# Attention in one core: three roundings moved from GpSimd to ScalarE, GpSimd's order changed, coefficients spread over three steps

## The chip, the cores and the metric

One of the eight cores of a Trainium2 chip runs the whole program. The metric is device time in microseconds (us) of one execution. The engines are TensorE (PE in the profile), VectorE (DVE), ScalarE (ACT), GpSimd (POOL) and SyncE (SP), which here only issues DMAs.

## The reference

Three layers follow each other: an attention with a memory term, a gated MLP, and a mixture of eight experts. The change lies in the first:

```
q, k, v: (4, 8, 576, 64) float32            # B, H, S, D: 32 heads
a     = softmax(q k^T / sqrt(D), causal)     # with 1e-9 added to the sum
local = a v
phi(x) = elu(x) + 1
mem   = (phi(q) M_prev) / (phi(q) z_prev + 1e-6)
g     = sigmoid(beta)
out   = g * mem + (1 - g) * local
```

## The kernel before

**Tiling.** Heads are taken in 16 pairs (n). q and k of a pair lie as 128 rows (two heads of 64) by 576 columns. A head has five query tiles (NT = 5), four of 128 rows and one of 64, so a pair has ten steps g and the stage 160. Tile i of a head is multiplied with the keys up to its diagonal.

**Two parts of each number.** To keep float32 accuracy each operand is split into a high part, rounded to the matmul's format (qH, kH, phiH, v_hl, pTH), and a low part, the difference (qL, kL, phiL, pTL). `split_qk`, `split_v` and `split_phi` on GpSimd make both: a cast, then a subtraction. kL is the last of `split_qk`.

**Stacking.** SyncE's queue then copies the parts within on-chip memory, so that high and low parts lie above each other in 128 rows: twelve DMAs a pair for q and k (`stack_qk`, lines 172 and 173), four for phi (`stack_phi`). Its order in a pair is stack_qk(n+1), load_qk(n+2), stack_phi(n+1), load_v(n+2), a chunk of the gated MLP's weights, store_x(n-1). load_qk waits for the splits and for phi, as q_raw and k_raw have one buffer each. The stacked tiles have two.

**A step.** TensorE runs at step g the score tile g (lines 325 to 336; the first of a pair waits for all twelve stacks), the transposes of the probabilities of tile g-2 (346), and the value product of tile g-4 (360 to 369). VectorE runs row_max(g) (479, 482), low_probs(g-3) (492, writes pTL) and gather_out(g-5) (501). ScalarE runs exponent(g) (407, 410) and high_probs(g-2) (420, writes pTH). Into these queues other work is put by hand at chosen steps of the ten: on ScalarE scale_k (389, scales k_raw once k has landed) at step 0, phi_negative (394) at 1, phi_exponent (398) at 2, high_gv (424) at 5; on VectorE phi_sum (469) at step 4.

**Coefficients.** When a head's five output tiles are gathered, `coefficients` on VectorE forms the denominators (509), their reciprocals (512) and the products with the gates (516), all at the first step of the head after next. GpSimd's `finish_head` waits for them and mixes the two parts (284, 286, 289). A wait in the middle of an engine's queue holds all that is behind it.

**GpSimd's order** in iteration n is finish_head(2n-2), split_qk(n+1), split_v(n+1), finish_head(2n-1), split_phi(n+1), split_gv (294).

Of the kernel before, what the change touches and what calls it, by code (L numbers as in the profile page):

```python
# [12 lines left out]
P = 128  # L13
# [30 lines left out]
def attention_program(nc, sh, gv_chunks, q_pairs, k_pairs, v_pairs, mz_pairs, beta, rms_g, x_dram):  # L44
# [14 lines left out]
    with ExitStack() as ctx:  # L59
# [53 lines left out]
        phi_exp = sem("phi_exp")  # L113
        phi_ready = sem("phi_ready")
        split_chain = sem("split_chain")
        phi_high = sem("phi_high")
        qk_split = sem("qk_split")
        v_split = sem("v_split")
# [104 lines left out]
        @block.gpsimd  # L223
        def _(pool):
            pool.dma_start(gtmp[:, :], bass.AP(beta.tensor, 0, [[0, P], [0, B], [1, H]])
                           ).then_inc(beta_loaded, 16)
            pool.memset(ident[:, :], 0.0).then_inc(consts_ready, 1)
            pool.memset(causal_bf[:, :], 0.0).then_inc(consts_ready, 1)
            pool.wait_ge(consts_ready, 2)
            pool.affine_select(out=ident[:, :], in_=ident[:, :], compare_op=ALU.not_equal, fill=1.0,  # L230
                               base=0, pattern=[[-1, P]], channel_multiplier=1).then_inc(consts_ready, 1)

            pool.affine_select(out=causal_bf[:, :], in_=causal_bf[:, :], compare_op=ALU.is_ge, fill=NEG,
                               base=0, pattern=[[-1, P]], channel_multiplier=1).then_inc(consts_ready, 1)
            pool.wait_ge(consts_ready, 3)
            pool.tensor_copy(ident_bf[:, :], ident[:, :]).then_inc(consts_ready, 1)
            pool.wait_ge(pads_ready, PADS)

            def split_qk(n):
                pool.wait_ge(qk_loaded, 32 * (n + 1))  # L240
                if n > 0:
                    pool.wait_ge(qk_stacked, 16 * QK_STACKS * n)
                pool.tensor_copy(qH[:, :], q_raw[:, :]).then_inc(split_chain, 1)
                pool.wait_ge(k_scaled, n + 1)
                pool.tensor_copy(kH[:, :], k_raw[:, :]).then_inc(split_chain, 1)
                pool.wait_ge(split_chain, 6 * n + 1)
                pool.tensor_tensor(qL[:, :], q_raw[:, :], qH[:, :].bitcast(F32), ALU.subtract).then_inc(split_chain, 1)
                pool.wait_ge(split_chain, 6 * n + 2)
                pool.tensor_tensor(kL[:, :], k_raw[:, :], kH[:, :].bitcast(F32), ALU.subtract).then_inc(qk_split, 1)

            def split_v(n):
                pool.wait_ge(v_loaded, 32 * (n + 1))
                if n >= 2:
                    pool.wait_ge(pv_done, 2 * NT * (n - 1))
                vo, mo = v_hl[n % 2], mz_hl[n % 2]
                pool.tensor_copy(vo[:, :, :, 0, 0:D], v_raw[:, :, :, :]).then_inc(split_chain, 1)
                pool.tensor_copy(mo[:, :, 0, :], mz_raw[:, :, :]).then_inc(split_chain, 1)
                pool.wait_ge(split_chain, 6 * n + 5)
                pool.tensor_tensor(mo[:, :, 1, :], mz_raw[:, :, :], mo[:, :, 0, :].bitcast(F32), ALU.subtract
                                   ).then_inc(split_chain, 1)  # L260
                pool.wait_ge(split_chain, 6 * n + 6)
                pool.tensor_tensor(vo[:, :, :, 1, 0:D].rearrange("p t a c -> p (t a) c"),
                                   v_raw[:, :, :, :].rearrange("p t a c -> p (t a) c"),
                                   vo[:, :, :, 0, 0:D].bitcast(F32).rearrange("p t a c -> p (t a) c"),
                                   ALU.subtract).then_inc(v_split, 1)

            def split_phi(n):
                pool.wait_ge(phi_ready, n + 1)
                if n > 0:
                    pool.wait_ge(phi_stacked, 16 * PHI_STACKS * n)  # L270
                pool.tensor_copy(phiH[:, :], phi_e[:, :]).then_inc(phi_high, 1)
                pool.wait_ge(phi_high, n + 1)
                pool.tensor_tensor(phiL[:, :], phi_e[:, :], phiH[:, :].bitcast(F32), ALU.subtract
                                   ).then_inc(phi_split, 1)

            def finish_head(h):
                n, a = h // 2, h % 2
                pool.wait_ge(coef_ready, h + 1)
                if h > 0:
                    pool.wait_ge(x_ready, h)  # L280
                src, dst = o_sb[a], x_sb[n % 2][:, :, a * D:(a + 1) * D]
                if a == 0 and n >= 2:
                    pool.wait_ge(x_stored[n % 2], 32 * (n // 2))
                pool.tensor_tensor(att_part[:, :, :], src[:, :, 0:D],
                                   coef[a][:, :, 0:1].to_broadcast([P, NT, D]), ALU.mult).then_inc(parts_done, 1)
                pool.tensor_tensor(dst, src[:, :, DV:DV + D],
                                   coef[a][:, :, 1:2].to_broadcast([P, NT, D]), ALU.mult).then_inc(parts_done, 1)
                pool.wait_ge(parts_done, 2 * h + 2)
                pool.tensor_tensor(dst, dst, att_part[:, :, :], ALU.add).then_inc(x_ready, 1)

            def split_gv(c):
                pool.wait_ge(gv_high, c + 1)
                part = gv_part(c)
                pool.tensor_tensor(gvL[:, part], gv_raw[:, part], gvH[:, part].bitcast(F32), ALU.subtract
                                   ).then_inc(gv_low, 1)

            for n in range(-1, PAIRS + 1):
                if n >= 1:
                    finish_head(2 * n - 2)
                if n + 1 < PAIRS:  # L300
                    split_qk(n + 1)
                    split_v(n + 1)
                if n >= 1:
                    finish_head(2 * n - 1)
                if n + 1 < PAIRS:
                    split_phi(n + 1)
                if gv_chunk(n) is not None:
                    split_gv(gv_chunk(n))

# [73 lines left out]
        def _(act):  # L383
# [3 lines left out]
            def scale_k(n):  # L387
                act.wait_ge(qk_loaded, 32 * (n + 1))
                act.activation(k_raw[:, :], k_raw[:, :], ACT.Copy, scale=D ** -0.5).then_inc(k_scaled, 1)

            def phi_negative(n):
                if n > 0:
                    act.wait_ge(phi_split, n)
                act.activation(phi_e[:, :], q_raw[:, :], ACT.Relu, scale=-1.0).then_inc(phi_min, 1)
# [30 lines left out]

            act.wait_ge(pads_ready, PADS)
            scale_k(0)
            phi_negative(0)
            phi_exponent(0)
            for g in range(STEPS + 2):  # L430
                if g < STEPS:
                    exponent(g)
                if 0 <= g - 2 < STEPS:
                    high_probs(g - 2)
                n = g // (2 * NT)
                if n + 1 < PAIRS:
                    if g % (2 * NT) == 0:
                        scale_k(n + 1)
                    if g % (2 * NT) == 1:
                        phi_negative(n + 1)  # L440
                    if g % (2 * NT) == 2:
                        phi_exponent(n + 1)
                if g % (2 * NT) == 5 and gv_chunk(n) is not None:
                    high_gv(gv_chunk(n))

        @block.vector
        def _(dve):
# [55 lines left out]
                                      "p (m x) -> p m x", m=2)[:, :, 0:2 * DV].rearrange("p m (t c) -> p m c t", t=2),  # L503
                                  AX.X, ALU.add).then_inc(o_ready, 1)

            def coefficients(h):
                a = h % 2
                dve.wait_ge(o_ready, NT * (h + 1))
                dve.tensor_tensor(den[:, :, :], o_sb[a][:, :, D::DV],
                                  bass.AP(eps, 0, [[2, P], [0, NT], [1, 2]]), ALU.add).then_inc(fin_chain, 1)  # L510
                dve.wait_ge(fin_chain, 2 * h + 1)
                dve.reciprocal(rden[:, :, :], den[:, :, :]).then_inc(fin_chain, 1)
                dve.wait_ge(fin_chain, 2 * h + 2)
                if h >= 2:
                    dve.wait_ge(parts_done, 2 * (h - 1))
                dve.tensor_tensor(coef[a][:, :, :], rden[:, :, :], gates[:, h:h + 1, :].to_broadcast([P, NT, 2]),
                                  ALU.mult).then_inc(coef_ready, 1)

            phi_sum(0)
            for g in range(STEPS + 6):  # L520
                if g < STEPS:
                    row_max(g)
                if 0 <= g - 3 < STEPS:
                    low_probs(g - 3)
                if 0 <= g - 5 < STEPS:
                    gather_out(g - 5)
                if g >= 10 and g % NT == 0:
                    coefficients(g // NT - 2)
                if g % (2 * NT) == 4 and g // (2 * NT) + 1 < PAIRS:
                    phi_sum(g // (2 * NT) + 1)  # L530

# [984 lines left out]
```

## Time and profile before

| | |
|---|---|
| Three runs | 1217.49, 1221.95, 1223.60 us; median 1221.95 |
| The profiled execution | 1217.09 us, of which its span 1215.1 us |
| Busy, share of the span | TensorE 91%, VectorE 47%, GpSimd 42%, ScalarE 35% |
| Mean granted TensorE clock | 0.969 of full speed |

The span goes from the first instruction to the last. Attention takes the first 344 us of it, the gated MLP and the experts the rest. A busy TensorE is not TensorE at its peak, since matmuls overlap in the records.

### The profile page before, as it was taken

How to read it: one execution, taken by the hardware profiler on the slowest of the kernel's cores; microseconds unless marked ns; L12 is line 12 of the kernel's file. 1: busy time of each engine (PE TensorE's matmuls, PEld its weight loads, DVE VectorE, ACT ScalarE, POOL GpSimd, SP SyncE). 2: the span in 40 equal slices, each digit the busy share in tenths (PEclk: the TensorE clock that was granted, in tenths of full speed). 3: DMA queues.
4: the chain of work that ended last, by engine and by line, in shares of the span. 5: the costliest groups of instructions: out<-in, count | busy, mean ns of one | idle time of the engine just before them, and what ended most of it. 6: DMA issues, size and time to landing. Idle time of an engine off the chain costs nothing. (4 is left out here: it accounts for less than half of the span.)

```text
span 1215.1 us, 19107 instructions
## 1 busy us (share of the span) xinstructions
PE 1106.7 (91%) x6132; PEld 925.9 (76%) x6132; DVE 567.0 (47%) x1240; ACT 423.8 (35%) x871; POOL 511.3 (42%) x564
## 2 busy tenths in 40 slices
PE   1988988998969999999999999999369999999996
PEld 1877877877858888888888888888258888888885
DVE  1677777776743333333333333333362526680410
ACT  2566656565532121111111112111133343434342
POOL 4678888888420000000000100000036768886752
PEclk9899899998989999999999999999779999999998
DMA  6778798978430000000000000000464435562100
GB/s 142 172 216 220 202 226 236 229 199 215 98 126 10 18 18 19 30 23 18 18 18 18 18 18 18 18 9 11 157 205 136 139 107 188 200 209 83 62 25 0
DMA packets 66956, 123.68 MB, mean 102 GB/s; under 512 B 9946, under 2 KB 21506, under 8 KB 66886
## 3 DMA queue, kind: packets, MB, share of 16 engines
q1 hardware_dynamic: 62278, 111.27, 32.4%
q0 software_dynamic: 4608, 11.51, 3.1%
q8 instruction: 40, 0.66, 0.2%
q14 instruction: 30, 0.25, 0.1%
HBM read 70.60 MB, written 16.23 MB: 71 GB/s over the span
## 5 line engine op out<-in xcount | busy, mean ns | idle before, releaser
L740 POOL DMA_INDIRECT idlist<-ids,pos x18 | 18.9, 1051 | 448.6 <-DVE pos L980 448.6
L925 DVE TENSOR_TENSOR gs<-pg,sig 128x512 f32<-128x512 f32 x54 | 37.3, 692 | 243.3 <-ACT sig L863 243.3
L367 PE MATMUL heads_out<-v_hl,pTH 128*128 128x208 f32 x480 | 126.8, 296 | 0.0
L369 PE MATMUL heads_out<-v_hl,pTL 128*128 128x208 f32 x480 | 120.5, 283 | 0.0
L863 ACT ACTIVATE sig<-pg 128x512 f32<-128x512 f32 x54 | 32.3, 598 | 247.4 <-PE pv L777 247.4
L1404 DVE CAST wH<-w_raw 128x1024 fp32r<-128x1024 f32 x56 | 49.2, 881 | 128.6 <-PE ph L1252 84.9
L369 PEld LDWEIGHTS heads_out<-v_hl,pTL 128*128 128x128 f32 x480 | 96.4, 201 | 0.0
L367 PEld LDWEIGHTS heads_out<-v_hl,pTH 128*128 128x128 f32 x480 | 96.3, 201 | 0.0
L346 PE MATMUL turned<-ident,probs 128*128 128x128 f32 (+1 forms) x480 | 78.3, 273 | 19.7 <-DVE pTL L492 18.5
L1411 DVE TENSOR_TENSOR wL<-w_raw,wH 128x1024 fp32r<-128x1024 f32 x64 | 92.7, 1457 | 2.0 <-ACT wH L1332 2.0
L407 ACT ACTIVATE probs<-scores,neg_max 128x128 f32<-128x128 f32 (+3 forms) x128 | 67.4, 527 | 73.5 <-DVE neg_max L479 72.8
L774 PE MATMUL pg<-gvH,xH 128*128 128x512 f32 x216 | 89.2, 413 | 1.4 <-DVE xL L933 1.4
L795 PE MATMUL py<-woH,sH 128*128 128x512 f32 x216 | 87.5, 405 | 1.6 <-DVE sL L933 1.4
L479 DVE TENSOR_REDUCE neg_max<-scores 128x1 f32<-128x128 f32 (+3 forms) x128 | 62.2, 486 | 57.2 <-PE scores L327 56.6
L777 PE MATMUL pv<-gvH,xL 128*128 128x512 f32 x216 | 85.8, 397 | 0.0
L775 PE MATMUL pv<-gvH,xH 128*128 128x512 f32 x216 | 85.5, 396 | 0.0
L776 PE MATMUL pg<-gvH,xL 128*128 128x512 f32 x216 | 85.4, 396 | 0.0
L797 PE MATMUL py<-woH,sL 128*128 128x512 f32 x216 | 85.4, 395 | 0.0
L774 PE MATMUL pg<-gvL,xH 128*128 128x512 f32 x216 | 85.1, 394 | 0.0
L796 PE MATMUL py<-woL,sH 128*128 128x512 f32 x216 | 85.1, 394 | 0.0
L775 PE MATMUL pv<-gvL,xH 128*128 128x512 f32 x216 | 85.0, 394 | 0.0
L1250 PE MATMUL ph<-wH,cxH 128*128 x200 | 80.9, 405 | 2.5 <-DVE cxL L1416 2.5
(189 smaller groups left out, 2860.8 us busy)
## 6 DMA issues: line engine op xcount, KB each, us to landing
w_raw<-w SPq DMA_DIRECT2D x64, 512.0 KB, 4.3
kH_st<-kH SPq DMA_DIRECT2D x64, 144.0 KB, 2.8
kL_st<-kL SPq DMA_DIRECT2D x64, 144.0 KB, 3.0
gv_raw<-gv_chunks SPq DMA_DIRECT2D x12, 512.0 KB, 5.3
v_raw<-v_pairs SPq DMA_DIRECT2D x16, 320.0 KB, 3.5
y_mid<-yr SPq DMA_DIRECT2D x18, 264.0 KB, 2.1
q_raw<-q_pairs SPq DMA_DIRECT2D x16, 288.0 KB, 3.7
k_raw<-k_pairs SPq DMA_DIRECT2D x16, 288.0 KB, 4.5
```

The lines of the kernel that those rows point to most:

```text
L346: last = pe.transpose(turned[g % 2][:, j * rows:(j + 1) * rows], probs[g % 4][0:rows, j * P:(j + 1) * P], ident[0:rows, 0:rows])
L367: pe.matmul(out[:, 0:WIDE], pTH[g % 2][:, part], values, start=False, stop=False, skip_group_check=True)
L369: last = pe.matmul(out[:, 0:WIDE], pTL[g % 2][:, part], values, start=False, stop=(j == i), skip_group_check=True)
L774: pe.matmul(pg[b][:, :], xH[:, k, :], w[:, 0, k, cols], start=start, stop=stop)
L775: pe.matmul(pv[b][:, :], xH[:, k, :], w[:, 1, k, cols], start=start, stop=stop)
L776: pe.matmul(pg[b][:, :], xL[:, k, :], gvH[:, 0, k, cols], start=False, stop=end)
L777: mm = pe.matmul(pv[b][:, :], xL[:, k, :], gvH[:, 1, k, cols], start=False, stop=end)
L795: pe.matmul(py[:, :], sH[:, k, :], woH[:, k, :], start=(k == 0), stop=False)
L796: pe.matmul(py[:, :], sH[:, k, :], woL[:, k, :], start=False, stop=False)
L797: mm = pe.matmul(py[:, :], sL[:, k, :], woH[:, k, :], start=False, stop=(k == NC * KF - 1))
L1250: pe.matmul(ph[c][:, :], xH[:, k, :], weight(wH, par, k, c), start=begin, stop=False)
L1411: dve.tensor_tensor(wL[:, e % 2, i, :], w_raw[:, i, :], wH[:, e % 2, i, :].bitcast(F32), ALU.subtract).then_inc(w_ready, 1)
```

## The change

ScalarE now rounds q, k and phi (new functions `high_q`, `high_k`, `high_phi`), GpSimd only subtracts. GpSimd's iteration begins with split_qk, then the first finish_head, split_v, split_phi, the second finish_head and split_gv. On ScalarE high_q goes behind scale_k in step 0, high_k in step 1, phi_negative in step 2, phi_exponent in step 3 and high_phi in step 6. The three operations of the coefficients stand in three consecutive steps of VectorE, and their consumers' counts follow.

```
 # GpSimd
             def split_qk(n):
-                pool.wait_ge(qk_loaded, 32 * (n + 1))
-                if n > 0:
-                    pool.wait_ge(qk_stacked, 16 * QK_STACKS * n)
-                pool.tensor_copy(qH[:, :], q_raw[:, :]).then_inc(split_chain, 1)
-                pool.wait_ge(k_scaled, n + 1)
-                pool.tensor_copy(kH[:, :], k_raw[:, :]).then_inc(split_chain, 1)
-                pool.wait_ge(split_chain, 6 * n + 1)
+                pool.wait_ge(qk_high, 2 * n + 1)
                 pool.tensor_tensor(qL[:, :], q_raw[:, :], qH[:, :].bitcast(F32), ALU.subtract).then_inc(split_chain, 1)
-                pool.wait_ge(split_chain, 6 * n + 2)
+                pool.wait_ge(qk_high, 2 * n + 2)
                 pool.tensor_tensor(kL[:, :], k_raw[:, :], kH[:, :].bitcast(F32), ALU.subtract).then_inc(qk_split, 1)
             def split_phi(n):
-                pool.wait_ge(phi_ready, n + 1)
-                if n > 0:
-                    pool.wait_ge(phi_stacked, 16 * PHI_STACKS * n)
-                pool.tensor_copy(phiH[:, :], phi_e[:, :]).then_inc(phi_high, 1)
                 pool.wait_ge(phi_high, n + 1)
...
             for n in range(-1, PAIRS + 1):
+                if n + 1 < PAIRS:
+                    split_qk(n + 1)
                 if n >= 1:
                     finish_head(2 * n - 2)
                 if n + 1 < PAIRS:
-                    split_qk(n + 1)
                     split_v(n + 1)
+                    split_phi(n + 1)
                 if n >= 1:
                     finish_head(2 * n - 1)
-                if n + 1 < PAIRS:
-                    split_phi(n + 1)
 # ScalarE
+            def high_q(n):
+                if n > 0:
+                    act.wait_ge(qk_stacked, 16 * QK_STACKS * n)
+                act.activation(qH[:, :], q_raw[:, :], ACT.Copy).then_inc(qk_high, 1)
+
+            def high_k(n):
+                act.wait_ge(k_scaled, n + 1)
+                act.activation(kH[:, :], k_raw[:, :], ACT.Copy).then_inc(qk_high, 1)
+
+            def high_phi(n):
+                act.wait_ge(phi_ready, n + 1)
+                if n > 0:
+                    act.wait_ge(phi_stacked, 16 * PHI_STACKS * n)
+                act.activation(phiH[:, :], phi_e[:, :], ACT.Copy).then_inc(phi_high, 1)
...
                     if g % (2 * NT) == 0:
                         scale_k(n + 1)
+                        high_q(n + 1)
                     if g % (2 * NT) == 1:
+                        high_k(n + 1)
+                    if g % (2 * NT) == 2:
                         phi_negative(n + 1)
-                    if g % (2 * NT) == 2:
+                    if g % (2 * NT) == 3:
                         phi_exponent(n + 1)
+                    if g % (2 * NT) == 6:
+                        high_phi(n + 1)
 # VectorE
-            for g in range(STEPS + 6):
+            for g in range(STEPS + 8):
...
-                if g >= 10 and g % NT == 0:
-                    coefficients(g // NT - 2)
+                if g >= 10 and g % NT < 3:
+                    (denominators, inverses, coefficients)[g % NT](g // NT - 2)
```

## Rows read from the trace of the kernel before

**Rows 1.** Windows: two pairs (length, busy by engine, TensorE's clock, DMA share, GB/s)
```profile
149.60:168.70 19.10, 16.48 (x133) 14.47 (x133) 14.75 (x36) 11.40 (x24) 16.44 (x18) 1.00 0.90 221
168.70:188.20 19.50, 16.89 (x138) 14.80 (x137) 16.21 (x40) 12.32 (x25) 16.81 (x19) 1.00 0.84 215
```

**Rows 2.** Waits, 60 to 320 us (total us, times, longest)
```profile
POOL att_part L284 <- DVE coef L516: 34.4, 19, 4.1
...
PE scores L325 <- DMA kL_st<-kL: 11.6, 8, 2.1
...
SPq L172 <- POOL kL L249: 54.4, 13, 5.3
```

**Rows 3.** Timeline, TensorE: first score tiles of pairs (start, us, idle before)
```profile
62.45 0.24 PE L325 MATMUL scores<-kH_st,q_st 128*128 128x128 f32 x1
...
120.18 0.33 PE L325 MATMUL scores<-kH_st,q_st 128*128 128x128 f32 x1 [2.10 <-DMA kL_st<-kL]
...
198.49 0.33 PE L325 MATMUL scores<-kH_st,q_st 128*128 128x128 f32 x1 [2.09 <-DMA kL_st<-kL]
...
295.80 0.33 PE L325 MATMUL scores<-kH_st,q_st 128*128 128x128 f32 x1 [2.06 <-DMA kL_st<-kL]
...
315.85 0.24 PE L325 MATMUL scores<-kH_st,q_st 128*128 128x128 f32 x1
```

**Rows 4.** Timeline, all engines: one round from stack to stack and first tile
```profile
149.61 0.47 SPq L172 DMA_DIRECT2D q_st<-qH  x1
...
160.11 0.33 PE L325 MATMUL scores<-kH_st,q_st 128*128 128x128 f32 x1 [0.95 <-DMA kL_st<-kL]
...
161.67 0.16 DVE L509 TENSOR_TENSOR den<-o_sb,eps 128x10 f32<-128x10 f32 x1
...
162.11 0.17 DVE L516 TENSOR_TENSOR coef<-rden,gates 128x10 f32<-128x10 f32 x1
...
162.36 0.72 POOL L284 TENSOR_TENSOR att_part<-o_sb,coef 128x320 f32<-128x320 f32 x1 [2.16 <-DVE coef L516]
...
163.65 0.69 ACT L389 ACTIVATE k_raw<-k_raw 128x576 f32<-128x576 f32 x1 [1.34 <-DMA k_raw<-k_pairs]
...
164.67 0.67 POOL L243 CAST qH<-q_raw 128x576 fp32r<-128x576 f32 x1
...
164.91 0.68 ACT L394 ACTIVATE phi_e<-q_raw 128x576 f32<-128x576 f32 x1
...
167.28 1.43 POOL L249 TENSOR_TENSOR kL<-k_raw,kH 128x576 fp32r<-128x576 f32 x1
...
168.74 0.46 SPq L172 DMA_DIRECT2D q_st<-qH  x1
...
178.88 0.23 PE L325 MATMUL scores<-kH_st,q_st 128*128 128x128 f32 x1
```

**Rows 5.** Groups by line, 60 to 320 us (busy us, mean ns)
```profile
L294 POOL TENSOR_TENSOR gvL<-gv_raw,gvH 128x1024 fp32r<-128x1024 f32 x12 | 28.4, 2364 | 0.0
...
L243 POOL CAST qH<-q_raw 128x576 fp32r<-128x576 f32 x13 | 8.7, 666 | 0.0
```

**Rows 6.** Windows of single heads
```profile
120.00:131.20 11.20, 11.02 (x67) 9.89 (x68) 5.80 (x16) 5.50 (x11) 7.57 (x10) 0.70 0.79 227
131.20:140.20 9.00, 8.34 (x69) 7.27 (x68) 7.42 (x20) 5.65 (x11) 8.12 (x9) 1.00 0.92 233
...
168.50:178.90 10.40, 8.44 (x70) 7.38 (x70) 8.82 (x20) 5.65 (x11) 9.52 (x11) 1.00 0.83 192
```

**Rows 7.** Timeline, 171 to 175 us: GpSimd, VectorE, then TensorE
```profile
171.27 1.45 POOL L262 TENSOR_TENSOR v_hl<-v_raw,v_hl 128x640 fp32r<-128x640 f32 x1
...
171.44 1.31 DVE L509 TENSOR_TENSOR den<-o_sb,eps 128x10 f32<-128x10 f32 x1
...
174.28 0.30 PE L346 MATMUL turned<-ident,probs 128*128 128x128 f32 x1 [1.07 <-DVE pTL L492]
```

**Rows 8.** Window ahead of the next stacks
```profile
169.00:170.00 1.00, 0.73 (x7) 0.76 (x8) 1.00 (x3) 0.94 (x2) 1.00 (x2) 1.00 0.15 37
```

More of the change, by code:

```diff
@@ L115, in attention_program @@
         split_chain = sem("split_chain")
+        qk_high = sem("qk_high")
         phi_high = sem("phi_high")
@@ L257, in split_v @@
                 pool.tensor_copy(mo[:, :, 0, :], mz_raw[:, :, :]).then_inc(split_chain, 1)
-                pool.wait_ge(split_chain, 6 * n + 5)
+                pool.wait_ge(split_chain, 4 * n + 3)
                 pool.tensor_tensor(mo[:, :, 1, :], mz_raw[:, :, :], mo[:, :, 0, :].bitcast(F32), ALU.subtract
                                    ).then_inc(split_chain, 1)
-                pool.wait_ge(split_chain, 6 * n + 6)
+                pool.wait_ge(split_chain, 4 * n + 4)
                 pool.tensor_tensor(vo[:, :, :, 1, 0:D].rearrange("p t a c -> p (t a) c"),
@@ L427, in _ @@
             scale_k(0)
+            high_q(0)
+            high_k(0)
             phi_negative(0)
             phi_exponent(0)
+            high_phi(0)
             for g in range(STEPS + 2):
@@ L504, in gather_out, with denominators, inverses, coefficients @@
                                   AX.X, ALU.add).then_inc(o_ready, 1)
-            def coefficients(h):
-                a = h % 2
+            def denominators(h):
                 dve.wait_ge(o_ready, NT * (h + 1))
-                dve.tensor_tensor(den[:, :, :], o_sb[a][:, :, D::DV],
+                dve.tensor_tensor(den[:, :, :], o_sb[h % 2][:, :, D::DV],
                                   bass.AP(eps, 0, [[2, P], [0, NT], [1, 2]]), ALU.add).then_inc(fin_chain, 1)
+            def inverses(h):
                 dve.wait_ge(fin_chain, 2 * h + 1)
                 dve.reciprocal(rden[:, :, :], den[:, :, :]).then_inc(fin_chain, 1)
+            def coefficients(h):
                 dve.wait_ge(fin_chain, 2 * h + 2)
@@ L515, in coefficients @@
                     dve.wait_ge(parts_done, 2 * (h - 1))
-                dve.tensor_tensor(coef[a][:, :, :], rden[:, :, :], gates[:, h:h + 1, :].to_broadcast([P, NT, 2]),
-                                  ALU.mult).then_inc(coef_ready, 1)
+                dve.tensor_tensor(coef[h % 2][:, :, :], rden[:, :, :],
+                                  gates[:, h:h + 1, :].to_broadcast([P, NT, 2]), ALU.mult).then_inc(coef_ready, 1)
             phi_sum(0)
-            for g in range(STEPS + 6):
+            for g in range(STEPS + 8):
                 if g < STEPS:
```

## The prediction

> **What bounds the kernel now.** I first read busy time by stretch. The reader is to see that no engine is full: in two consecutive pairs of heads, 19.1 and 19.5 us long, TensorE is busy for 16.48 and 16.89 us at full clock, GpSimd for 16.44 and 16.81, the DMA engines for 0.90 and 0.84 of the time [rows 1]. So order decides. The attention stage has one period per pair. Counting from the first score tile of a pair, line 325, it runs from 62.45 to 315.85 us, which is 13 pairs and 253.40 us, 19.49 us each [rows 3].
>
> Then the waits between 60 and 320 us [rows 2]. TensorE waits 11.6 us, 8 times, for the last stacked copy of k; SyncE waits 54.4 us for kL (line 249) before it can issue the stacks; GpSimd waits 34.4 us for the coefficients. A reader should join these three into a circle. The timeline of one pair shows it [rows 4]. With 160.11 (the pair's first tile) as zero: coefficients of the earlier head at 2.00 to 2.17, finish_head from 2.25, its three operations until qH can start at 4.56, kL from 7.17 to 8.60, the first stack issued at 8.63, and the next pair's first tile at 18.77. From first stack to first tile is 10.50 us where TensorE waited (149.61 to 160.11) and 10.14 where it did not. 8.63 + 10.50 = 19.13 us, the period of an undisturbed pair. So the kernel is bound by coefficients, finish_head, split_qk, twelve stacking DMAs and the first tile, in series.
>
> Last, heads one by one [rows 6]. TensorE's own length for a pair, where it isn't held, is about 8.4 + 9.0 = 17.4 us (8.4 is the pair from 160.11 to 178.88 less its second head of 10.4; 9.0 is the window at 131.2). Two things lengthen it. The granted clock is 0.70 in the head that begins at 120.18 after a wait of 2.10 us, a mixture of the two levels 1.2 and 2.4 GHz, and that head lasts 11.2 us instead of 8.4. After another wait of 2.09 us, at 198.49, the clock stayed [rows 3], so it doesn't follow every time. I count three such heads in the 13 periods, the first after 120.18 and the last after 295.80, each behind a wait of about 2 us. The other is a second head of 10.4 us, six times.
>
> **GpSimd against VectorE.** In the head of 10.4 us the addition `den` took 1.31 us, beginning 0.17 us after the v subtraction (line 262, 1.45 us) and ending with it. TensorE then waited 1.07 us for pTL [rows 7]. Its twin `coef` at 162.11, with GpSimd idle, took 0.17 [rows 4]. I find this block in six of the 13 pairs, in L509 or L516, and each such head is 1.3 us longer.
> The Trainium skill, page "SBUF — State Buffer", section "Who interferes with whom", says that a VectorE instruction with both inputs in SBUF and a GpSimd instruction that reads SBUF exclude each other for the whole instruction, whichever began first. The trace agrees (1.31 against 0.17 us). By that rule a change that fills GpSimd's idle time just as coefficients are computed is a danger; the second rival below is this danger.
>
> **The change, part by part.**
> Taken from GpSimd: three casts a pair (qH, kH, phiH), 3 x 0.67 = 2.0 us [rows 5]. Given to ScalarE: three copies of the same 128x576, which the trace does not show with this output type. The nearest rows are the scaling copy of line 389, same shape, 0.69 us, and the Relu of line 394, 0.68 [rows 4]; the cast on GpSimd took 0.67 [rows 5]. So 0.67 to 0.69 bounds it, and I take 0.68, 2.0 us a pair. The longest of all, the gated weights, stay where they were.
>
> Moved ahead: split_qk goes before finish_head, its twelve DMAs with it; SyncE's queue keeps its order, so nothing is overtaken there. The 2.3 us of finish_head and the 2.0 us before the coefficients leave the circle. What is late next is k_raw: its landing ends ScalarE's wait of 1.34 us at 163.65, that is 3.54 after the tile and 14.04 after the first stack at 149.61 [rows 4]. It can't come sooner, as load_qk stands behind the stacks in SyncE's queue. From there: scale_k to 4.23, high_q to 4.9; then exponent and high_probs of the next step, which in the trace put the operation after them (line 394) at 4.80, now 0.68 later, so high_k runs from 5.48 to 6.15. The kL subtraction, 1.43 us, ends at 7.6; qL, 1.43 us from 4.9, is done by 6.3 and does not hold it. high_q also waits for the stacks of its pair, but the first tile has waited for the same ones. First stack at 7.7 instead of 8.63. New circle: 7.7 + 10.5 = 18.2 us.
>
> ScalarE's queue: behind high_q wait exponent(1) and high_probs(-1), and for them turn_probs and value_product; that is up to 0.68 us on TensorE's first head. Zero would hold if TensorE was late anyway, since then k_raw has already landed. I take 0.6. high_k takes the place of phi_negative, that of phi_exponent, so they cost nothing more; phi_exponent in step 3 and high_phi in step 6 lie where ScalarE waits for VectorE's maxima. Uncovered, high_phi costs its 0.68.
>
> Coefficients spread over three steps: before, they put 162.28 - 161.67 = 0.6 us into one step of VectorE, twice a pair [rows 4]; now each step has a third of it, 0.2. Gain between 0 and 2 x 0.4 us; I take 0.3. The blocks of GpSimd move: the subtraction of v no longer always meets the head's first step, but the gated weights' 2.36 us [rows 5] come to stand across the next pair's first step, qL and kL (2 x 1.43) across step 2, and phiL (line 273) across step 7. In steps 2 and 7 the next maximum has to wait for a long score tile anyway, which covers most of a block of up to 1.3; in step 0 some 0.3 to 0.8 is uncovered. I set 0 to 1.3 us a pair and take 0.6.
> The six blocks of before, 6 x 1.3 = 7.8 us, were largely hidden, since the wait for the stacks shrank by about as much; so I count no gain for them.
> V and M: split_v now stands behind finish_head, 2.3 us, but split_qk before it begins no later and is 1.3 us shorter, so it moves by about a microsecond; value_product asks for it only in the next pair. phiL is asked for by stack_phi behind twelve stacks and two loads, and store_x asks for the second head after those. All nothing; if the cover were gone, it would be that microsecond.
>
> TensorE's chain is then 17.4 + 0.6 - 0.3 + 0.6 = 18.3 us (17.1 to 19.1 with both ends), beside the circle of 18.2. As the longer of two that scatter, I take 18.4. With waits no longer than 0.8 us, and none of 2 us, I expect the heads at clock 0.70 to go, which is in the figure: the 19.49 contains them. Gain: 13 x (19.49 - 18.4) = 14.2 us. The two pairs ahead of 62.45 fill the pipe and the last has no next split, so they get nothing.
>
> The floor is the DMA engines: 0.90 x 19.1 = 17.2 and 0.84 x 19.5 = 16.4 us of work a pair, and ahead of the next stacks there is a stretch of nearly 2 us with little traffic, 0.15 from 169 to 170 us [rows 8]. The shorter period uses up 1.1 us of that.
>
> **Rivals.**
> 1. *The DMA engines bind.* For: they are nearly full in the whole period but those two microseconds. If stacks and k_raw land 0.7 us later as the gap closes, the period is 18.9: 13 x 0.59 = 8 us, profiled about 1209. Against: that gap is larger than what I take out. Chance 0.12.
> 2. *GpSimd blocks VectorE at the head's first steps,* as in rows 7. Two full blocks a pair there, at 1.3 us each as in the six heads, give 17.4 + 2.6 = 20.0 us, 13 x 0.5 = 7 us slower, profiled 1224. It decides from 2.1 us a pair on. For: GpSimd has lost its idle time in steps 0 and 1. Against: the orders put the long subtractions mostly over steps 2 and 7. Chance 0.13.
> 3. *The circle isn't broken.* high_k stands behind a whole step of ScalarE, which stands behind k_raw; if k_raw lands a microsecond later against the tile, kL ends at 8.6 as before. Then only the clock is better, three heads by at most 11.2 - 8.4 = 2.8 us, half of it taken by the wait that then comes back: 4 us faster, profiled 1213. Chance 0.15.
> 4. *As forecast,* 0.60.
>
> **How the numbers follow.** The profiled execution took 1217.09 us (span 1215.1 and 2.0 around it); the three runs have their median at 1221.95, and all four average 1220.0, from which I count: 1220.0 - 14.2 = 1206. The likeliest case alone, periods of 17.9 to 18.9, gives 1199 to 1212. The range runs from 17.7 us a pair, 23 less, 1197, to 1219, which takes in the first and third rival; beyond it lies the second, and little below. 0.5% (6.1 us) is about what a measurement of this kernel can tell. Faster by more: case 4 almost whole and most of rival 1, 0.70. Within: rival 3 and the remainder, 0.17. Slower: 0.13.
>
> **What the changed profile would show.** First tiles 18.2 to 18.6 us apart; kL ending 7.6 after the first tile where TensorE waits; SyncE's wait for kL shorter than 54.4; GpSimd's wait for coefficients gone; TensorE's wait at the first tile under 0.8; clock 1.00 in all heads after 62 us; DMA share 0.93 or more. I am wrong if den, coef or phi_sum often take over 1 us and the next pTL ends TensorE's wait (rival 2), if first stack to first tile exceeds 11 us with TensorE waiting (rival 1), or if kL still ends at 8.6 (rival 3).

## The result, and the profile after

The changed kernel took 1191.45 us in the median of four runs (1189.54 to 1194.55), the kernel before 1222.78 beside it: a ratio of 0.9753, 95% interval 0.9715 to 0.979, or 2.5% faster. Forecast were 1206 and a range of 1197 to 1219. The direction and the circle of the kernel before were right; the gain is about twice the forecast one, 31.3 us in the medians and 27.55 in the profiled executions against 14.2.

The profiled execution took 1189.54 us, that of before 1217.09. First the chain's end points, the first score tiles of pairs (line 325 is line 316 now; columns as in [rows 3]):

```profile
59.20 0.33 PE L316 MATMUL scores<-kH_st,q_st 128*128 128x128 f32 x1
...
112.31 0.33 PE L316 MATMUL scores<-kH_st,q_st 128*128 128x128 f32 x1
...
129.69 0.23 PE L316 MATMUL scores<-kH_st,q_st 128*128 128x128 f32 x1
...
289.48 0.33 PE L316 MATMUL scores<-kH_st,q_st 128*128 128x128 f32 x1 [0.33 <-DMA kL_st<-kL]
```

The same 13 periods take 289.48 - 59.20 = 230.28 us, 17.71 each, against 253.40 and 19.49 in [rows 3]: 23.1 us of the gain. 3.25 us came ahead of them (59.20 against 62.45), the rest, 1.2 us, behind them and outside the span.

The waits between 60 and 320 us, the same view as [rows 2]:

```profile
POOL qL L242 <- ACT qH L385: 26.9, 13, 4.8
POOL att_part L275 <- DVE coef L533: 17.0, 4, 5.9
...
PE turned L337 <- DVE pTL L506: 14.1, 39, 0.7
...
ACT k_raw L380 <- DMA k_raw<-k_pairs: 6.0, 7, 1.3
...
PE scores L316 <- DMA kL_st<-kL: 3.1, 5, 1.3
...
SPq L173 <- POOL kL L244: 31.5, 13, 3.6
```

TensorE's wait for the stacks fell from 11.6 to 3.1 us, SyncE's for kL from 54.4 to 31.5. GpSimd still waits for coefficients, but four times, all near the stage's end, instead of 19 times; within a pair it now waits for ScalarE's qH. ScalarE waits for k's landing about as long as before (7.3 us then, also 7 times). Windows of whole pairs (as [rows 1]) show a short one, one near the mean and the longest:

```profile
95.50:112.30 16.80, 16.30 (x134) 14.54 (x134) 15.85 (x38) 13.03 (x27) 14.45 (x15) 1.00 0.91 243
112.30:129.70 17.40, 16.28 (x136) 14.60 (x135) 15.44 (x38) 13.37 (x27) 14.96 (x15) 1.00 0.92 247
...
236.20:255.60 19.40, 16.82 (x135) 14.69 (x134) 16.27 (x40) 14.33 (x29) 16.22 (x16) 1.00 0.92 243
```

TensorE is now busy for 16.3 of 16.8 to 17.4 us, and the clock is 1.00 in every pair from 24 us on. One round, the pair that begins at 112.31 (as [rows 4]):

```profile
114.95 0.69 ACT L380 ACTIVATE k_raw<-k_raw 128x576 f32<-128x576 f32 x1
115.55 0.67 ACT L385 ACTIVATE qH<-q_raw 128x576 fp32r<-128x576 f32 x1
...
116.29 1.44 POOL L242 TENSOR_TENSOR qL<-q_raw,qH 128x576 fp32r<-128x576 f32 x1 [1.42 <-ACT qH L385]
...
116.79 0.69 ACT L389 ACTIVATE kH<-k_raw 128x576 fp32r<-128x576 f32 x1
...
117.69 1.44 POOL L244 TENSOR_TENSOR kL<-k_raw,kH 128x576 fp32r<-128x576 f32 x1
...
119.15 0.47 SPq L173 DMA_DIRECT2D q_st<-qH  x1
```

The first stack is issued 6.84 us after the first tile, against 8.63 in [rows 4]. k_raw is scaled at 2.64, 0.02 us after its landing, against 3.54. In step 7 the block that the prediction feared, a VectorE operation held while a GpSimd subtraction runs, is there:

```profile
126.11 1.42 POOL L264 TENSOR_TENSOR phiL<-phi_e,phiH 128x576 fp32r<-128x576 f32 x1 [0.60 <-ACT phiH L395]
...
126.61 0.95 DVE L533 TENSOR_TENSOR coef<-rden,gates 128x10 f32<-128x10 f32 x1
...
127.48 0.68 DVE L493 TENSOR_REDUCE neg_max<-scores 128x1 f32<-128x512 f32 x1
```

`coef` takes 0.95 us instead of 0.17, as in 21 of the 32 heads (0.94 to 1.44 us). Yet the maximum behind it starts at once: this second head lasted 9.12 us, and the shortest, 8.49, had the block too.

### The profile page after: what moved, and what is told of

It reads as the page before. It is cut to its first block and busy times, and to the rows that moved or that the text cites. A ratio compares the mean times of both kernels' runs of the same rounds, so it can differ in the third digit from the quotient of the medians.

```text
span 1187.8 us, 19092 instructions
## 1 busy us (share of the span) xinstructions
PE 1092.2 (92%) x6132; PEld 914.4 (77%) x6132; DVE 580.8 (49%) x1240; ACT 443.3 (37%) x919; POOL 476.8 (40%) x516
## 5 line engine op out<-in xcount | busy, mean ns | idle before, releaser
L757 POOL DMA_INDIRECT idlist<-ids,pos x18 | 18.9, 1050 | 448.9 <-DVE pos L997 448.9
L358 PE MATMUL heads_out<-v_hl,pTH 128*128 128x208 f32 x480 | 121.5, 287 | 0.0
L360 PE MATMUL heads_out<-v_hl,pTL 128*128 128x208 f32 x480 | 115.6, 275 | 0.0
L360 PEld LDWEIGHTS heads_out<-v_hl,pTL 128*128 128x128 f32 x480 | 92.4, 193 | 0.0
L358 PEld LDWEIGHTS heads_out<-v_hl,pTH 128*128 128x128 f32 x480 | 92.3, 192 | 0.0
L337 PE MATMUL turned<-ident,probs 128*128 128x128 f32 (+1 forms) x480 | 75.7, 266 | 16.9 <-DVE pTL L506 15.2
L1282 PE MATMUL pyc<-wH,hH 128*128 x200 | 80.9, 404 | 2.4 <-POOL hL L1194 2.4
```

Of the source, the lines that this page charges most:

```text
L358: pe.matmul(out[:, 0:WIDE], pTH[g % 2][:, part], values, start=False, stop=False, skip_group_check=True)
L360: last = pe.matmul(out[:, 0:WIDE], pTL[g % 2][:, part], values, start=False, stop=(j == i), skip_group_check=True)
L1282: pe.matmul(py[:, :], hH[:, k, :], weight(wH, par, i, c), start=begin, stop=False)
```

## The experiments

Each ratio is to the kernel before on the same chip. "Period" is the mean of the same 13 periods in the run's one profiled execution. The two profiles of the changed kernel give 17.71 and 18.06, so periods less than about 0.4 us apart tell nothing, and the medians decide. With the order alone the profiled execution was the fastest (5.1 us under the median), in the first filler run the slowest (6 us over it).

| Kernel | Median, us | Ratio, 95% interval | Period, us |
|---|---|---|---|
| changed | 1191.45 | 0.9753 (0.9715 to 0.979) | 17.71 |
| order only | 1210.06 | 0.9928 (0.9894 to 0.9963) | 18.79 |
| roundings only | 1198.60 | 0.9805 (0.9784 to 0.9825) | 18.52 |
| spread only | 1304.45 | 1.0682 (1.0664 to 1.07) | 25.40 |
| changed, coefficients together | 1213.62 | 0.9943 (0.9925 to 0.9962) | 19.24 |
| the same, tensor_scalar | 1230.97 | 1.0066 (1.0043 to 1.0089) | 20.52 |
| the same, kept from meeting | 1193.44 | 0.9764 (0.9714 to 0.9815) | 17.92 |
| order and spread, casts on GpSimd | 1192.97 | 0.9757 (0.9719 to 0.9795) | 17.77 |
| changed, tensor_scalar | 1189.82 | 0.9736 (0.9694 to 0.9777) | 17.69 |
| before, two semaphores for stacks | 1208.77 | 0.9898 (0.9843 to 0.9954) | 18.93 |
| changed, two semaphores | 1190.29 | 0.9739 (0.9689 to 0.9789) | 17.98 |
| before with filler matmuls | 1224.47 | 1.0026 (1.0005 to 1.0048) | 20.44 |
| together, with filler | 1201.60 | 0.9836 (0.9786 to 0.9886) | 18.45 |
| changed, q rounded first | 1183.65 | 0.9683 (0.9662 to 0.9704) | 17.21 |
| changed, again | 1192.87 | 0.9755 (0.9733 to 0.9778) | 18.06 |

### GpSimd's order alone

```
 # kernel before
+                if n + 1 < PAIRS:
+                    split_qk(n + 1)
                 if n >= 1:
                     finish_head(2 * n - 2)
                 if n + 1 < PAIRS:
-                    split_qk(n + 1)
                     split_v(n + 1)
```

> The kernel before with one edit: GpSimd runs split_qk ahead of the first finish_head; casts stay on GpSimd, coefficients stay together. Theory (the circle stack, first tile, coefficients, finish_head, split_qk is what was broken): k_raw has landed and is scaled 4.2 us after the first tile, two casts and two subtractions then end at about 7.8, next stack 7.9 instead of 8.6 to 9.3, periods near 18.2 and fewer heads at a low clock: 15 to 24 us faster than before (ratio 0.980 to 0.988). Rival 'relief' (the gain is GpSimd's casts gone): within 4 us of before. Rival 'VectorE' (the gain is the spread coefficients, no more blocks of over 1 us ahead of pTL): within 4 us of before.

Measured: 10.8 us faster (1210.06 against 1220.88), less than expected. The circle was broken: the next stack goes out 6.7 us after the first tile, 12.0 us pass from first stack to first tile, and TensorE waits there once, for 0.3 us. But all 13 pairs had the block, eleven on `coef` with 1.24 us and two on `den` with 1.3; all periods lie between 18.7 and 19.2, and most second heads last 10.15 us. Before, six of 13 pairs had it; here the v subtraction begins 11.6 us after the first tile in every pair, and the two meet every time. Both rivals fell, and my theory had only half.

### The roundings alone

```
 # changed kernel, with GpSimd's order of before, and in step 0 and 5 of VectorE:
-                if g >= 10 and g % NT < 3:
-                    (denominators, inverses, coefficients)[g % NT](g // NT - 2)
+                if g >= 10 and g % NT == 0:
+                    denominators(g // NT - 2)
+                    inverses(g // NT - 2)
+                    coefficients(g // NT - 2)
```

> The changed kernel with GpSimd's order and the coefficients' place of before: only the three roundings on ScalarE, with its steps. Theory (circle): finish_head ends 4.6 us after the first tile as high_q does (4.9), then only two subtractions, 2.9 us, so kL ends near 7.7 where TensorE waits and 8.1 where not: 10 to 18 us faster than before. Rival 'relief': nearly all of the gain, 25 us or more. Rival 'VectorE': none, within 4 us.

Measured: 22.3 us faster, between the circle's theory and relief's, whose 25 us the interval does not exclude; the run with the casts back on GpSimd, below, does. Where TensorE waits for the stacks the next stack goes out at 7.4 to 7.8 us, as worked out. `coef` was never blocked here (0.17 us in all 32 heads), only `den`, which took 0.9 us in eight pairs; that this makes up the surplus over the circle's 10 to 18 us is not shown.

### The spread coefficients alone

> The kernel before with one edit: the coefficients in three steps. Theory (circle): coefficients come at 5.5 us after the first tile instead of 2.2, finish_head and split_qk follow in series, stack at about 12, period about 22: 30 to 45 us slower than before. Rival 'VectorE': 5 to 10 us faster. Rival 'relief': no change within 4 us.

Measured: 83.6 us slower, twice the expectation. Four rows of its profile, from the first tile at 92.10 to the next at 117.68:

```profile
99.94 0.16 DVE L519 TENSOR_TENSOR coef<-rden,gates 128x10 f32<-128x10 f32 x1
...
100.17 0.72 POOL L284 TENSOR_TENSOR att_part<-o_sb,coef 128x320 f32<-128x320 f32 x1 [8.54 <-DVE coef L519]
...
105.07 1.92 POOL L249 TENSOR_TENSOR kL<-k_raw,kH 128x576 fp32r<-128x576 f32 x1
...
117.68 0.48 PE L325 MATMUL scores<-kH_st,q_st 128*128 128x128 f32 x1 [4.83 <-DMA kL_st<-kL]
```

The coefficients stand on the circle, 7.84 us after the tile instead of 2.2. TensorE waits 4.2 to 6.3 us at each later first tile. At all twelve first tiles between 42 and 321 us the clock fell, nine times within the wait and three times up to 0.4 us behind it, and at the lower clock the steps that lead to the coefficients take longer. That this made the cost twice the expected one fits these rows; no run takes the clock out of it. The same edit is worth 22 us in the changed kernel (next run) and costs 84 in the one before.

### The changed kernel with the coefficients together

> The changed kernel with the three operations of the coefficients together in step 0 and 5 again. Theory (circle): the coefficients are off the circle, so this costs only 0.4 us of VectorE's step and the blocks that fall there, 0 to 6 us slower than the changed kernel, still 22 us or more faster than before. Rival 'VectorE': 10 to 20 us slower than the changed kernel.

Measured: 22.2 us slower than the changed kernel (1213.62 against 1191.45), so the circle's theory fell here. VectorE, GpSimd, TensorE of this run at one pair, then two of its second heads, one at a low clock and one not:

```profile
73.76 1.45 POOL L257 TENSOR_TENSOR v_hl<-v_raw,v_hl 128x640 fp32r<-128x640 f32 x1
...
73.99 1.24 DVE L533 TENSOR_TENSOR coef<-rden,gates 128x10 f32<-128x10 f32 x1
...
76.31 0.30 PE L337 MATMUL turned<-ident,probs 128*128 128x128 f32 x1 [1.26 <-DVE pTL L506]
```

```profile
111.90:123.60 11.70, 9.96 (x69) 8.64 (x68) 8.52 (x20) 6.21 (x12) 9.62 (x10) 0.85 0.93 236
152.50:162.60 10.10, 8.35 (x69) 7.28 (x68) 8.53 (x20) 6.22 (x12) 8.02 (x10) 1.00 0.94 235
```

The block stands in each of the 13 pairs, once on `den`; a period is 18.7 us, or 20.3 to 20.8 where the clock falls behind the idle 1.26 us.

### Is it the block, or three operations in one step?

```
 # together, one input and an immediate or a per-partition scalar each
-                dve.tensor_tensor(den[:, :, :], o_sb[h % 2][:, :, D::DV],
-                                  bass.AP(eps, 0, [[2, P], [0, NT], [1, 2]]), ALU.add).then_inc(fin_chain, 1)
+                for c, small in enumerate((1e-9, 1e-6)):
+                    at = D + c * DV
+                    dve.tensor_scalar(den[:, :, c:c + 1], o_sb[h % 2][:, :, at:at + 1], small, None, ALU.add
+                                      ).then_inc(fin_chain, 1)
...
+                    dve.tensor_scalar(coef[h % 2][:, :, c:c + 1], rden[:, :, c:c + 1], gates[:, h, c:c + 1], None,
+                                      ALU.mult).then_inc(coef_ready, 1)
```

> The changed kernel with the coefficients together in steps 0 and 5, as in the run before it, but each of their operations with one tensor input (the sum and the product as tensor_scalar, five small operations instead of three). Theory 'block': with the coefficients together a period was 18.7 us because one two-input operation of 10 columns waited 1.1 us for GpSimd's v subtraction in the head's first step; with one input it takes about 0.2 us, the second head shrinks from 10.15 to near 9.0 and the period from 18.7 to 17.5 to 17.9: 12 to 20 us faster than the run with them together. Rival 'too much in one step' (three or five operations in one step cost TensorE, block or not): the same time as that run or slower, second heads of 10 us or more.

Measured: 17 us slower than together. It did not take the block away, and it put five operations in the place of three, so it tells the two theories apart in nothing:

```profile
156.88 1.36 DVE L524 TENSOR_SCALAR den<-o_sb 128x5 f32<-128x5 f32 x2
...
168.35 0.24 DVE L524 TENSOR_SCALAR den<-o_sb 128x5 f32<-128x5 f32 x2
```

Two sums of five columns took 1.36 us beside GpSimd's subtraction and 0.24 without it. The Trainium skill, "SBUF — State Buffer", section "Who interferes with whom", says that `tensor_scalar` can enter a mode that uses both port pairs and so contend with GpSimd, too. The trace agrees in that the operation was held; in which mode it ran no trace shows.

The next run keeps the two apart by order instead:

```
 # together; in GpSimd's split_v, ahead of the subtraction of v
+                if n >= 2:
+                    pool.wait_ge(coef_ready, 2 * n - 2)
```

> The run with the coefficients together (period 18.7 us, second heads 10.15), with one wait more: GpSimd's v subtraction begins only when the coefficients of that step are done, so that the two can't meet. GpSimd has 4 us a pair to spare there. Theory 'block': coef takes 0.17 us instead of 1.24, TensorE's idle of 1.26 us goes, second heads last 9.0 to 9.2, periods 17.5 to 17.9: 15 to 22 us faster than the run with them together, near the changed kernel. Rival 'too much in one step': second heads stay at 10 us, no gain.

```profile
143.52 0.17 DVE L535 TENSOR_TENSOR coef<-rden,gates 128x10 f32<-128x10 f32 x1
...
143.83 1.44 POOL L259 TENSOR_TENSOR v_hl<-v_raw,v_hl 128x640 fp32r<-128x640 f32 x1 [0.62 <-DVE coef L535]
```

```profile
140.20:149.30 9.10, 8.43 (x69) 7.36 (x69) 7.53 (x20) 6.24 (x13) 8.08 (x10) 1.00 0.93 208
```

One wait of 0.62 us on GpSimd makes the kernel 20.2 us faster than with the coefficients merely together (1193.44 against 1213.62). `coef` is 0.17 us in all 32 heads, second heads are 9.1 to 9.8 us and no clock falls between 36 us and the stage's end. So it is the block, with the clock that falls behind it; three operations in one step cost no more than the 2 us by which this run and the changed kernel differ, whose intervals overlap.

### The changed kernel with tensor_scalar

> The changed kernel (coefficients spread) with the same one-input operations. Theory 'place': the changed kernel's blocks of 0.95 to 1.4 us on coef, two in three of them, fall in steps 2 and 7 where VectorE waits for a long score tile anyway, so taking them away gives only 0 to 5 us over the changed kernel. Rival 'blocks still cost' : 10 us or more faster than the changed kernel, periods of 16.9.

Measured: 0.9736 against 0.9753, no difference. The blocks stayed (`coef`'s two operations take 1.07 to 1.59 us in 28 of 32 heads), so this run again took nothing away. It shows that blocks in 28 heads instead of 21, in steps 2 and 7, cost nothing that can be measured.

### Order and spread, casts left on GpSimd

> The kernel before with the new GpSimd order and the spread coefficients, but all casts still on GpSimd. Theory: the two bottlenecks in series, circle and block, are both gone, so nearly the whole gain appears: 24 to 32 us faster than before, within 6 us of the changed kernel, whose roundings on ScalarE then bring little. Rival 'relief': GpSimd, with 16.9 us of work a pair, becomes the bound at a period near 18.5: 10 us or more slower than the changed kernel.

Measured: 29.2 us faster, within 2 us of the changed kernel. The roundings' place is worth nothing that can be measured once the other two are made, although GpSimd then has 2.0 us more work a pair. That rules out relief. From the scaling of k to the next first stack it is 4.2 us in both kernels in the mean, whichever engine rounds.

### The circle cut elsewhere

```
-        qk_stacked = sem("qk_stacked")
+        qk_stacked = [sem(f"qk_stacked{a}") for a in range(2)]
...
-        QK_STACKS, PHI_STACKS = 12, 4
+        QK_STACKS, PHI_STACKS = 6, 4
...
-                if a == 0 and i == 0:
-                    pe.wait_ge(qk_stacked, 16 * QK_STACKS * (n + 1))
+                if i == 0:
+                    pe.wait_ge(qk_stacked[a], 16 * QK_STACKS * (n + 1))
```

> The kernel before with one edit: the twelve stacking DMAs count on two semaphores, one for each head, and the first tile of a head waits for its own six. GpSimd's order, roundings and coefficients as before. Theory 'circle': first stack to first tile falls from 10.5 us to about 6.5, the circle to about 15 to 16, and the blocks alone hold the period, at 18.7 as in the run of the order alone: 8 to 16 us faster than before, no wait of TensorE at first tiles. Rival (what matters is when finish_head runs, not the circle's length): no change within 4 us.

> The changed kernel with the same edit. Theory: its periods of 16.8 to 19.1 us vary because circle (17.2 to 18.2) and TensorE's chain (about 17.1) take turns; with the circle out of the way 17.1 to 17.4 remain: 3 to 8 us faster than the changed kernel. Rival: the chain and the DMA engines hold it already, within 2 us of the changed kernel.

On the kernel before: 13.7 us faster, with every part of the change left out; TensorE never waits at a first tile. The period of 18.9 is not held by the blocks, as I had expected, since they came in three of the 13 pairs. What is late next is k_raw, which ScalarE awaits in the middle of its queue:

```profile
177.75 0.68 ACT L390 ACTIVATE k_raw<-k_raw 128x576 f32<-128x576 f32 x1 [3.77 <-DMA k_raw<-k_pairs]
...
179.79 0.41 PE L347 MATMUL turned<-ident,probs 128*128 128x128 f32 x2 [2.35 <-DVE pTL L493]
```

On the changed kernel it brings nothing (0.9739): a miss for the theory that the circle through the first tile still takes turns there. TensorE's wait at the first tile is gone, and ScalarE's for k has grown instead, from 6.0 us in 7 waits to

```profile
ACT k_raw L380 <- DMA k_raw<-k_pairs: 11.6, 10, 3.0
```

A shorter round is left that passes no first tile: first stack, k_raw's landing behind the stacks in SyncE's queue, scaling, rounding and subtraction of k, next first stack.

### The clock

Four heads of before ran at a granted clock near 0.69 [rows 6]. In both filler runs TensorE gets short matmuls, into a score bank that the next tile overwrites, where it would idle: 24 of them took 1.51 us, 20 took 1.28.

```
 # kernel before, at a pair's first tile, ahead of the wait for the stacks
+                    if n > 0:
+                        pe.wait_ge(exp_done, g - 2)
+                        for _ in range(24):
+                            pe.matmul(scores[:, bank:bank + P], ident_bf[:, :], causal_bf[:, :], start=True, stop=True)
 # together, ahead of the transposes of tile 5 of a pair
+                if i == 0 and g % (2 * NT) == NT:
+                    for _ in range(20):
+                        pe.matmul(scores[:, 512:512 + P], ident_bf[:, :], causal_bf[:, :], start=True, stop=True)
```

> The kernel before with 24 short matmuls (128x128 bf16, 1.3 us at full clock, into a score bank that the next tile overwrites) ahead of the wait for the stacks at each pair's first tile. Theory 'clock': the heads at a granted clock of 0.69 come from the 2 us in which TensorE idles there; filled to under 1 us no such head is left in 40 to 316 us, their heads last 8.4 to 8.7 instead of 11.0, and the circle keeps the period at 19.1 to 19.3: 2 to 6 us faster than before. Rival (the clock falls for another reason): three or four heads at 0.69 stay and the time is the same or longer by the fillers that TensorE had no room for, 0 to 8 us.

> The run with the coefficients together, and 20 short matmuls (128x128 bf16, 1.1 us at full clock, into a free score bank) where TensorE idles for 1.26 us behind the block. Theory 'clock': the five second heads of 11.8 to 12.2 us at a granted clock of 0.85 followed that idle time; filled, no head after 40 us has a low clock and all second heads last 10.1 to 10.3, 4 to 9 us faster than that run. Rival (the clock falls for another reason): heads of 11.7 us stay.

The first was 2.3 us slower and is half an answer. In its profile no first head after 60 us is low any more; but with the waits filled the block came in all 13 pairs (11 on `coef`, two on `den`), and six second heads fell instead, behind its 1.26 us. The second gave 12 us over the run without filler, and no head after 36 us is low. Two of its second heads, the latter with the block:

```profile
143.30:152.90 9.60, 9.11 (x89) 8.28 (x88) 7.24 (x20) 6.14 (x12) 8.83 (x10) 1.00 0.93 235
...
161.50:171.60 10.10, 9.54 (x89) 8.36 (x88) 8.53 (x20) 6.22 (x12) 8.02 (x10) 1.00 0.94 237
```

Part of the 12 us is that the filler also shifted the rhythm, so that only four pairs had the block, three of them on `coef`; what the clock alone gives back is an estimate of 5 x 1.6 = 8 us, from the 1.6 us by which each of the five low heads of the run without filler exceeded the others.

### q rounded before k is scaled

```
 # changed kernel; q_raw and k_raw count on q_loaded and k_loaded
                     if g % (2 * NT) == 0:
-                        scale_k(n + 1)
                         high_q(n + 1)
+                        scale_k(n + 1)
```

> The changed kernel with q and k counted on two semaphores and high_q ahead of scale_k, so that ScalarE rounds q while k still lands. If the landing of k_raw in ScalarE's queue sets the pairs of 18 to 19 us, they shorten by 0.3 to 0.7 us and the time falls by 2 to 6 us against the changed kernel; if TensorE's and VectorE's chain sets them, it stays within 1.5 us.

> The changed kernel itself, as the measure for the other run: 0.975 of the kernel before, within 0.002.

Measured: 1183.65 us, 0.9683 against 0.9755 for the changed kernel beside it, 9.2 us less and more than expected. ScalarE's only wait for k between 60 and 320 us is

```profile
ACT k_raw L380 <- DMA k_raw<-k_pairs: 1.3, 2, 0.8
```

instead of 6.0 over 7. Periods are 16.5 to 17.9 with one of 19.1. This is the fastest version of the study, 3.2% under the kernel before. From the scaling of k to the next first stack it is 3.5 us in the mean instead of 4.2, while TensorE's wait at first tiles did not shrink (3.9 us against 3.1). So what stands on ScalarE behind the wait for the landing held the longer pairs in good part. The changed kernel's own second profile has a wait of 1.62 us at a first tile with a low head behind it, and a period of 20.08 us; it scatters more than its first profile showed.

## Why the prediction was wrong

**The circle of the kernel before: right, and it was the bound.** Lengthening it alone costs 84 us, and cutting or shortening it at three other places gains 11 to 22 (order, two semaphores, roundings), each with TensorE's wait for the stacks gone or small.

**Its new length, 18.2: one term too long.** In the working the scaling of k begins 14.04 us after the first stack, and the next first stack goes out 7.7 - 3.54 = 4.16 after that. These two alone make 18.2, so the new circle needs no first tile. The 4.16 was right: 4.2 in the mean of the changed kernel's 13 periods. The 14.04 was read from the one pair in [rows 4]. Over the 13 pairs of before the scaling begins 12.5 to 14.1 us after the first stack, mean 13.56, and k_raw has landed after 13.09 in the mean; in the changed kernel the scaling begins after 12.7 to 14.1, mean 13.50. One late pair was taken for all. With the mean this round is 17.7. ScalarE's seven waits for k, the two semaphores that gained nothing, and q's place, which took 0.7 us out of the round and 9.2 us out of the kernel, all fit that it holds the longer periods.

**TensorE's chain, 17.4 + 0.6 - 0.3 + 0.6 = 18.3: the step that failed.** The two surcharges were not there in that size. The measured mean of 17.71 holds 0.25 us of waiting at first tiles, so 17.46 are left, with ScalarE's waits for k in it, and in the four pairs where ScalarE did not wait for k the period was 16.8 to 17.1.

The blocks' 0.6 was not there: blocks in 28 heads instead of 21 gave no other time (0.9736 against 0.9753). I had worked out that steps 2 and 7 cover a block and charged for it all the same. In step 0, where I had put 0.3 to 0.8 us, `den` took at most 0.53 us instead of 0.16.

ScalarE's 0.6 was charged to every pair and shows in few. First heads lasted 8.9 to 9.6 us in the four pairs where k was scaled 3.4 us or more after the tile, and 7.9 to 8.4 in the other nine; the mean is 8.52 against the 8.4 that I had counted from. With the casts on GpSimd the mean first head is 8.33 us.

Without both, 17.1 to 17.4 are left, the range's lower end; measured are 16.8 to 19.4, mean 17.71. That is 13 x (18.4 - 17.71) = 9.0 us of the 13.4 between the time that the same count gives for the profiled execution (1217.09 - 14.2 = 1202.9) and its 1189.54; the other 4.4 lie ahead of and behind the 13 periods.

**"I count no gain for the six blocks": wrong in its consequence.** It holds with the circle in place. With the circle broken by GpSimd's new order and the coefficients together, the block comes in every pair and is the next bound at 18.7 us and more, worth 20 to 22 us with the clock that falls behind it. The prediction had the pieces [rows 7] but treated the spread as 0.3 us. The order alone gives 11 us, the order and the spread 29; the roundings alone, which shorten the circle and don't bring the block on `coef`, give 22. The two semaphores, with GpSimd's old order, did not bring it in every pair either.

**No gain ahead of 62.45: wrong by 3.25 us.** The head of 11.0 us at a low clock behind the first wait went too (that pair takes 17.70 instead of 20.04 us); the wait shrank from 1.87 to 1.00.

**The clock: right in direction.** All four low heads behind waits at a first tile are gone in the profile of after; its second profile has one.

**The rivals.** The DMA engines did not bind throughout: their share rose from 0.83 to 0.91 in the mean of the 13 periods, and stack to tile is 10.67 us in the mean as against 10.62. But the prediction's sign of the first rival, more than 11 us with TensorE waiting, came twice. One of them:

```profile
243.85 0.47 SPq L173 DMA_DIRECT2D q_st<-qH  x1
...
255.64 0.33 PE L316 MATMUL scores<-kH_st,q_st 128*128 128x128 f32 x1 [1.26 <-DMA kL_st<-kL]
```

That is 11.79 us, and 11.23 at the other; these two periods, 19.4 and 19.1, are the longest. Why the stacks took longer there stays open. GpSimd's blocks moved as described, mostly away from the first step, so the second rival did not come; in the run with the coefficients together it did. Of the third, k_raw landing late did cost, but in some pairs only: kL ended 6.3 to 7.9 us after the tile, never at 8.6.

## What to carry to other kernels

When a circle through several engines holds a loop, price what is under it by the next bound alone: here 18.7 us with a block that before looked hidden and rare. Ask whether each link is needed to close the circle; here one first tile was not. A small VectorE operation of 10 columns beside GpSimd's long ones costs 1.2 us or nothing, by the step it stands in; put it where the engine waits for a long tile anyway, or order the two by one wait. Take a landing time from all its occurrences, don't put a surcharge on the path that your own account covers, and put work that needs no landing ahead of the wait for it.

## What the runs showed of the hardware

Between 36 and 345 us the 16 profiles show 57 stretches of low clock. Thirteen lie at the attention stage's end, within TensorE's wait of about 9 us for the next layer. Each of the other 44 began within a wait of TensorE of 0.90 to 5.9 us or up to 1.9 us behind its end. The twelve waits of the run with only the spread, 2.7 to 5.9 us, each had one; of the 61 waits of 1.2 to 1.32 us in all runs, 17 had. A head at 0.69 mixes the two levels, 1.2 and 2.4 GHz: a value product takes 0.41 us at the lower and 0.28 at the higher.

A `tensor_scalar` of five columns on VectorE is held by GpSimd as a two-input operation is (1.36 us for two against 0.24); a reciprocal of 10 columns took at most 0.22 us in all 512 cases. `coef`, with two inputs of 10 columns, took 0.94 to 1.44 us in 21 heads of the changed kernel and 0.16 in the other 11.
